# The MLP's residual u added on VectorE instead of by identity products on TensorE, and weights prepared two tiles ahead

**Profiler page.** One profiled execution on the slowest core, in us unless ns is written; L12 is line 12 of the kernel. 1 busy time (PEld: TensorE's weight loads), 2 busy tenths in 40 slices (PEclk: granted clock), 3 DMA queues, 4 the chain that ended last, 5 costly groups with the idle time before them and its releaser, 6 DMA issues. The chain is left out here.

```text
span 717.3 us, 11953 instructions
## 1 busy us (share of the span) xinstructions
PE 678.3 (95%) x3804; PEld 538.0 (75%) x3804; DVE 357.1 (50%) x829; ACT 392.7 (55%) x797; POOL 275.4 (38%) x245
## 2 busy tenths in 40 slices
PE   5899999999999989999999999999999899899986
PEld 3667667677676737888888888888888878788864
DVE  4778878778778736111121111211112768885671
ACT  3787777877777746323333333333334567666662
POOL 5445544455454021444544445444542013321210
PEclk9999999999999999999999999999999999999999
DMA  4213211122120792000000000000000000001102
GB/s 148 64 60 98 76 59 63 59 82 90 59 63 16 222 316 49 12 0 0 0 1 0 0 0 0 0 0 0 0 0 30 1 1 1 1 1 44 45 2 88
DMA packets 26875, 31.42 MB, mean 44 GB/s; under 512 B 9696, under 2 KB 20704, under 8 KB 26848
## 3 DMA queue, kind: packets, MB, share of 16 engines
q1 hardware_dynamic: 26848, 31.08, 13.8%
HBM read 26.75 MB, written 3.15 MB: 42 GB/s over the span
## 5 line engine op out<-in xcount | busy, mean ns | idle before, releaser
L910 DVE SCALAR_TENSOR_TENSOR hid_l<-psT,hid_h 128x512 fp32r<-128x512 f32 x48 | 33.2, 692 | 212.1 <-ACT hid_h L886 212.1
L443 ACT ACTIVATE probs<-psS,scale_bias 128x768 f32<-128x768 f32 x96 | 95.2, 992 | 37.7 <-DVE scale_bias L525 37.2
L934 POOL TENSOR_TENSOR w_l<-w_raw,w_h 128x512 fp32r<-128x512 f32 x48 | 62.0, 1291 | 134.5 <-ACT w_h L877 134.5
L515 DVE TENSOR_REDUCE negmax<-psS 128x1 f32<-128x768 f32 x96 | 91.6, 954 | 32.8 <-PE psS L350 28.8
L363 PE MATMUL psT<-ident,probs 128*128 128x128 f32 x576 | 83.5, 276 | 3.8 <-ACT pt L452 1.8
L877 ACT ACTIVATE w_h<-w_raw 128x512 fp32r (+1 forms) x48 | 30.3, 631 | 95.2 <-PE psS L843 95.2
L363 PEld LDWEIGHTS psT<-ident,probs 128*128 128x128 f32 x576 | 66.5, 141 | 20.6 <-issue 9.6
L349 PE MATMUL psS<-k_hh,q_lh 128*128 128x384 f32 x192 | 73.7, 384 | 7.2 <-ACT probs L443 2.8
L832 PE MATMUL psT<-x_h,w_h 128*128 x192 | 74.8, 390 | 0.7 <-DVEq L902 0.7
L832 PE MATMUL psT<-x_l,w_h 128*128 x192 | 74.8, 390 | 0.0
L832 PE MATMUL psT<-x_h,w_l 128*128 x192 | 74.8, 389 | 0.0
(11 more groups left out here) (192 smaller groups left out, 1388.3 us busy)
## 6 DMA issues: line engine op xcount, KB each, us to landing
raw<-qk SPq DMA_DIRECT2D x15, 768.0 KB, 4.6
w_raw<-w SPq DMA_DIRECT2D x16, 256.0 KB, 7.0
w_raw<-w SPq DMA_DIRECT2D x4, 1024.0 KB, 8.3
raw_v<-v_n SPq DMA_DIRECT2D x16, 192.0 KB, 2.3
out<-y_out SPq DMA_DIRECT2D x12, 256.0 KB, 2.0
raw<-qk SPq DMA_DIRECT2D x2, 384.0 KB, 3.4
q_hb<-bits SPq DMA_DIRECT2D x32, 18.0 KB
k_lb<-bits SPq DMA_DIRECT2D x32, 18.0 KB
```

What stands on the lines that cost most here:

```text
L443: nc.scalar.activation(probs[j % 3][:].rearrange("p (c n) -> p c n", c=2), psS[:, score_slot(p, j), :, 0:HALF], ACT.Exp, bias=scale_bias[: ...
L515: nc.vector.tensor_reduce(negmax[:, p, j:j + 1], psS[:, score_slot(p, j), :, 0:HALF], AXIS.XY, ALU.max, negate=True).then_inc(rowmax_ready, 1)
L934: nc.gpsimd.tensor_tensor(w2_l[s][:].rearrange("p a b -> p (a b)"), w2_raw[:, f, :], w2_h[s][:].rearrange("p a b -> p (a b)").bitcast(F32) ...
```

**Timings so far.**

| | before |
|---|---|
| median of 3 runs | 718.4 us |
| the profiled execution | 719.22 us |
| its span in the profile | 717.3 us |
| granted TensorE clock, share of full speed | 0.995 |
| TensorE (PE) busy | 678.3 us (95%), 3804 products |
| VectorE (DVE) busy | 357.1 us (50%) |
| ScalarE (ACT) busy | 392.7 us (55%) |
| GpSimd (POOL) busy | 275.4 us (38%) |
| first and last product of the MLP's blocks | 280.85 and about 548.4 us |

**Reference program.**

```python
def _moe_ref(x, U, V, w_ch1, w_ch2):
    xt = x.transpose(0, 2, 1)
    h = xt @ U @ V
    u = x + h.transpose(0, 2, 1)
    ch = np.maximum(u @ w_ch1, 0.0) @ w_ch2
    return (u + ch).astype(np.float32)
```

**Change tried.** The identity products are gone. GpSimd adds u_h and u_l into a new float32 tile u_full, one of its four parts in each of the tiles 0, 1, 14 and 15 of a block. The second products of the block's tile 0 open the sums (each bank waits until VectorE has added the block before out of it), those of tile 15 close them, and VectorE adds each bank of y to u_full. ScalarE and VectorE then split u_full, not the bank. The w1 parts are made two tiles ahead (tile f+2 in the buffer that tile f has just left) and the mixer's stage now makes those of tiles 0 and 1; the w2 parts stay one tile ahead, and are rounded after the relu as before. Steps 0 and 1 of a block stand outside the inner loop.

```diff
@@ mix_tokens
-                nc.scalar.activation(w1_h[:], w1_raw[:, 0, :, :], ACT.Copy)
+                for s in range(2):
+                    nc.scalar.activation(w1_h[s][:], w1_raw[:, s, :, :], ACT.Copy)
...
-                nc.gpsimd.tensor_tensor(w1_l[:], w1_raw[:, 0, :, :], w1_h[:].bitcast(F32), ALU.subtract)
+                for s in range(2):
+                    nc.gpsimd.tensor_tensor(w1_l[s][:], w1_raw[:, s, :, :], w1_h[s][:].bitcast(F32), ALU.subtract)
@@ channel_mlp
+        u_full = sb("u_full", [P, DT, TOK])
...
+        def around(f):
+
+            return f % FT if isinstance(f, int) else f
...
                 begin(n)
-                with eng.Fori(0, FT // 2 - 1) as k:
+                for s in range(2):
+                    step(n, s, s, False)
+                with eng.Fori(1, FT // 2 - 1) as k:
...
@@ TensorE
                     pe.wait_ge(hidden_done, g + 3)
+                    begins, ends = (isinstance(f, int) and f == at for at in (0, FT - 1))
                     for dt in range(DT):
-                        for w, h in ((w2_h, hid_h), (w2_h, hid_l), (w2_l, hid_h)):
-                            last = nc.tensor.matmul(y[dt], w[s][:, dt, :], h[s][:], start=False, stop=False)
+                        if begins:
+                            pe.wait_ge(y_added, DT * n + dt + 1)
+                        for m, (w, h) in enumerate(((w2_h, hid_h), (w2_h, hid_l), (w2_l, hid_h))):
+                            last = nc.tensor.matmul(y[dt], w[s][:, dt, :], h[s][:], start=(begins and m == 0),
+                                                    stop=(ends and m == 2))
+                        if ends and dt < DT - 1:
+                            last.then_inc(y_ready, 1)
                     last.then_inc(second_done, 1)
-
-                def residual(n, u, start):
-                    for dt in range(DT):
-                        last = nc.tensor.matmul(y[dt], con["ident_r"][:], u[:, dt, bass.ds(n * TOK, TOK)],
-                                                start=start, stop=not start)
-                        if not start:
-                            last.then_inc(y_ready, 1)
 
                 def begin(n):
                     first(n, 0, 0)
-                    pe.wait_ge(y_split, DT * (n + 1))
-                    residual(n, u_h, True)
...
-                run_tiles(pe, begin, step, lambda n: residual(n, u_l, False))
+                run_tiles(pe, begin, step, lambda n: None)
@@ ScalarE
                 def step(n, f, s, last):
                     g = FT * n + f
-                    nxt = 0 if last else f + 1
-                    round_first(g + 1, nxt, 1 - s)
                     act.wait_ge(first_done, g + 3)
                     act.wait_ge(second_done, g + 1)
                     nc.scalar.activation(hid_h[s][:], psT[:, s, 0:TOK], ACT.Relu).then_inc(relu_done, 1)
-                    round_second(g + 1, nxt, 1 - s)
+                    round_first(g + 2, around(f + 2), s)
+                    round_second(g + 1, around(f + 1), 1 - s)
 
                 def end(n):
                     for dt in range(DT):
-                        act.wait_ge(y_ready, DT * n + dt + 1)
-                        nc.scalar.activation(x_h[:, dt, bass.ds(n * TOK, TOK)], y[dt], ACT.Copy).then_inc(y_rounded, 1)
+                        act.wait_ge(y_added, DT * n + DT + dt + 1)
+                        nc.scalar.activation(x_h[:, dt, bass.ds(n * TOK, TOK)], u_full[:, dt, :], ACT.Copy).then_inc(y_rounded, 1)
@@ VectorE
                 def end(n):
-                    for dt in range(DT):
+                    def low(dt):
                         dve.wait_ge(y_rounded, DT * n + dt + 1)
                         at = (slice(None), dt, bass.ds(n * TOK, TOK))
-                        nc.vector.tensor_tensor(x_l[at], y[dt], x_h[at].bitcast(F32), ALU.subtract).then_inc(y_split, 1)
+                        nc.vector.tensor_tensor(x_l[at], u_full[:, dt, :], x_h[at].bitcast(F32),
+                                                ALU.subtract).then_inc(y_split, 1)
+
+                    for dt in range(DT):
+                        if dt < DT - 1:
+                            dve.wait_ge(y_ready, (DT - 1) * n + dt + 1)
+                        else:
+                            dve.wait_ge(second_done, FT * (n + 1) + 2)
+                        dve.wait_ge(u_joined, DT * n + dt + 1)
+                        nc.vector.tensor_tensor(u_full[:, dt, :], y[dt], u_full[:, dt, :], ALU.add).then_inc(y_added, 1)
+                        if dt >= 2:
+                            low(dt - 2)
+                    for dt in range(DT - 2, DT):
+                        low(dt)
@@ GpSimd
+                def join(n, dt):
+
+                    if dt == 0:
+                        pool.wait_ge(y_split, DT * (n + 1))
+                    at = (slice(None), dt, bass.ds(n * TOK, TOK))
+                    nc.gpsimd.tensor_tensor(u_full[:, dt, :], u_h[at].bitcast(F32), u_l[at].bitcast(F32),
+                                            ALU.add).then_inc(u_joined, 1)
+
                 def step(n, f, s, last):
                     g = FT * n + f
-                    nxt = 0 if last else f + 1
-                    low_first(g + 1, nxt, 1 - s)
-                    low_second(g + 1, nxt, 1 - s)
+                    low_first(g + 2, around(f + 2), s)
+                    if isinstance(f, int):
+                        join(n, f if f < 2 else f - FT + DT)
+                    low_second(g + 1, around(f + 1), 1 - s)
```

More of the change, by code:

```diff
@@ L702, in mix_tokens @@
         first_w_split = sem("first_w_split")
-        w1_h, w1_l, w2_h, w2_l = (parts[n][0] for n in ("w1_h", "w1_l", "w2_h", "w2_l"))
+        w1_h, w1_l = parts["w1_h"], parts["w1_l"]
+        w2_h, w2_l = parts["w2_h"][0], parts["w2_l"][0]
         banks = [psT[:, 0, :], psT[:, 1, :], psO[:, 0, :], psO[:, 1, :]]
@@ L793, in channel_mlp @@
         hidden_done = sem("hidden_done")
+        u_joined = sem("u_joined")
         y_ready = sem("y_ready")
+        y_added = sem("y_added")
         y_rounded = sem("y_rounded")
@@ L818, in _ @@
                     sp.sem_inc(weights_ready, CH)
-                sp.sem_inc(weights_ready, FT * (MLP_BLKS - 1) + 1)
+                sp.sem_inc(weights_ready, FT * (MLP_BLKS - 1) + 2)
                 load_expert_weights(sp)
@@ L886, in step @@
                     nc.scalar.activation(hid_h[s][:], psT[:, s, 0:TOK], ACT.Relu).then_inc(relu_done, 1)
-                    round_second(g + 1, nxt, 1 - s)
+                    round_first(g + 2, around(f + 2), s)
+                    round_second(g + 1, around(f + 1), 1 - s)
                 def end(n):
                     for dt in range(DT):
-                        act.wait_ge(y_ready, DT * n + dt + 1)
-                        nc.scalar.activation(x_h[:, dt, bass.ds(n * TOK, TOK)], y[dt], ACT.Copy).then_inc(y_rounded, 1)
-                act.sem_inc(w1_rounded, 1)
+                        act.wait_ge(y_added, DT * n + DT + dt + 1)
+                        nc.scalar.activation(x_h[:, dt, bass.ds(n * TOK, TOK)], u_full[:, dt, :], ACT.Copy).then_inc(y_rounded, 1)
+                act.sem_inc(w1_rounded, 2)
                 act.sem_inc(w2_rounded, 1)
@@ L905, in _ @@
                 dve.sem_inc(y_split, DT)
+                dve.sem_inc(y_added, DT)
                 def step(n, f, s, last):
@@ L936, in low_second @@
                                             ALU.subtract).then_inc(w2_split, 1)
+                def join(n, dt):
[4 more added lines that the diff above has]
+                                            ALU.add).then_inc(u_joined, 1)
                 def step(n, f, s, last):
                     g = FT * n + f
-                    nxt = 0 if last else f + 1
-                    low_first(g + 1, nxt, 1 - s)
-                    low_second(g + 1, nxt, 1 - s)
-                pool.sem_inc(w1_split, 1)
+                    low_first(g + 2, around(f + 2), s)
+                    if isinstance(f, int):
+                        join(n, f if f < 2 else f - FT + DT)
+                    low_second(g + 1, around(f + 1), 1 - s)
+                pool.sem_inc(w1_split, 2)
                 pool.sem_inc(w2_split, 1)
```

**Effect.** New time over old: 0.993, so faster.

The changed kernel takes 713.95 us (median of 4 runs, 712.54 to 714.81) against 718.88 us for the kernel before in the same comparison (4 runs, 716.94 to 719.72). The ratio is 0.993, with a 95% interval of 0.9906 to 0.9954, so 4.9 us less. A later comparison on one chip gave 713.54 against 718.12 us, ratio 0.9945 (0.9926 to 0.9963).

What follows compares the result with a forecast made beforehand. The prediction took TensorE, without idle time in the MLP's blocks, to bound the kernel. Savings of 4.2 us at two inner boundaries, 0.9 ahead of the first block and 0.2 at the end made 5.3 us: 713.1 us, range 711.5 to 715.0.

Steps and rivals of the forecast that it cites:

- The sum: Saving of the whole change: 4.2 us at inner boundaries, 0.9 ahead of the first block, 0.2 at the end; 5.3 us.
- An inner boundary costs 2.1 us: Between MLP blocks, identity products add 0.94 and 1.17 us to two TensorE steps; two boundaries give 4.2 us.
- 0.9 us ahead of the first block: At the MLP's start, removing the four identity products before the first block saves 0.9 us, estimated by the same step.
- The last four products give back only 0.2 us: At the MLP's end, TensorE finishes 0.9 us earlier, but VectorE's additions and subtractions end at 551.2, leaving 0.2 us.
- Added work hides: Inside blocks, GpSimd's additions fit its idle time and VectorE's start under the last tile's products; no cost in the sum.
- The feared case: At block boundaries, VectorE's eight operations delay the next hidden tile, idling TensorE some 4 us each: 723 us; slower, chance 0.02.
- The earlier rounding of the weights starts nothing sooner on the path: In the MLP, preparing weights earlier lets nothing on the path start sooner; no saving in the sum.
- The prediction's rule: In the MLP's gapless TensorE stretch, each removed product saves its own length, about 0.23 us, if other engines keep up.

**Why the prediction was right.**

**The main cause.** The time fell because identity products were taken out of a TensorE stream that had no gaps. From the first product of the MLP to its last second product the kernel before took 266.40 us and the changed one 261.04, while the way from there to the next stage fell from 4.54 to 4.06 us: 5.84 us. With the 24 products put back alone, into a bank that nobody reads, the first of these stretches was 265.96 us, so 4.92 of its 5.36 us come back with the products: 4.5 are the 20 that lie in it, at 0.227 us each, and 0.4 that they and their neighbours step a little slower, which stays unexplained. The stretch that is left is nearly the bare stream: the 1151 steps of its 1152 products, at the 2.49 us that eleven of them take at the first boundary, make 260.5 us.

**The forecast time and range** (713.1 us, 711.5 to 715.0; measured 713.95). The sum foresaw 5.3 us; the traces show 5.84 in the touched stretches, and the medians 4.9 and, in the later comparison, 4.6. So the terms were 0.5 us too small in sum. That the medians come nearer to the 5.3 than the traces do is luck: they are blurred by drops of the granted clock elsewhere, worth about 1.6 us each in the traces. The kernel before took 716.85 to 718.26 us in its six runs with a mean granted clock of 0.998, and 719.33 to 721.08 in the eight with 0.991 or less. At the same clock, 0.988 to 0.990, the two kernels are 6.0 us apart (medians 720.6 of 7 runs and 714.5 of 4, in part on different chips), near the 5.84 of the traces.

**"An inner boundary costs 2.1 us", and 0.9 us ahead of the first block.** Right. The two steps of the first boundary, 1.17 and 1.40 us, both became 0.23. These terms make 5.1 us against 5.36 measured. What was left out is small: the identity products and products beside the identity products also stepped a little slower (eleven steps took 2.54 us at the first boundary before, 2.49 after). The prediction read the whole 1.40 us as identity products; with the products put back and no wait the step was 1.16 us, so 0.24 of it was a wait for VectorE's last low part. It went away too, since the freed bank is now needed only a tile later.

**The last four products give back only 0.2 us.** Right in kind, undersized: 0.48. VectorE does end the stage now, 0.25 us after TensorE, but it ended 3.53 us after the last second product began, where 3.95 had been estimated. Its eight operations took 5.03 us from 539.92 on, where 8 x 0.65 make 5.2; the other 0.25 us must be an earlier start, which the prediction does not give. With u left out altogether this way took 3.60 us instead of 4.06, so VectorE's additions still hold back 0.46 us there.

**"Added work hides."** Right inside the blocks: with GpSimd's sums and VectorE's additions left out the stretch was 261.01 us, against 261.04. The feared case, a first hidden tile held back by VectorE, was 1.1 us away: the tile was ready at 371.89 and needed at 373.01.

**"The earlier rounding of the weights starts nothing sooner on the path."** This is the step that failed, though it cost the forecast nothing. It is true only while the identity products stand: with the new order of the weights alone the stretch from the MLP's first to its last second product stayed at 266.40 us. With the identity products gone and the weights one tile ahead, it took 265.37 us instead of 261.04, and the kernel 717.61 us against 719.93 for the kernel before beside it. At each boundary ScalarE rounded the weights of tile 1 only behind the block's last x_h, GpSimd's low part (1.58 us) came after that, and TensorE lost 1.9 us; another 0.5 us went at the MLP's start, behind the cast of wvg. The prediction's rule had the condition "as long as the other engines keep up", and it looked only at the work that was added. The weights' preparation, which was there all along, would not have kept up.

Its slack could have been read before. GpSimd's low part for tile 1 at the first boundary:

```profile
372.34 1.29 POOL L929 TENSOR_TENSOR w_l<-w_raw,w_h 128x512 fp32r<-128x512 f32 x1 [3.83 <-ACT w_h L873]
```

It ended at 373.63, and tile 1 began at 373.91, 0.28 us later. Counted from the start of the old block's last second product, tile 1 was due after 5.11 us before and after 2.95 in the changed kernel, 2.16 sooner. The chain of the weights hardly moved with the change of the sums: with the weights one tile ahead it ended 4.83 us after that product before, and 4.71 with u added on VectorE (366.70 to 371.41). So 0.28 us to spare became a wait of 1.8. The early weights are worth 4.3 of the 5.4 us, by not losing them. That the forecast held all the same is luck in this step: the early weights were part of the change, and the prediction gave no price for doing without them.

**What to carry to other kernels.**

Products that only copy or add something (an identity, a residual) cost a whole step each when TensorE is the only engine without gaps; move them to an engine with idle time, and then look which preparation had been hiding behind them, because its slack shrinks by about what you removed (here from 0.28 us to a wait of 1.8). Read that slack from the trace before, producer's end against consumer's start, at the first tile after each seam, not in the steady state. For a change under 1%, compare the stretches that it touches in the traces; they repeated to 0.03 us here, while medians moved by 1 to 2 us through stages that no edit touched.

**What the runs showed of the hardware.**

**The granted clock at a change of stage.** Between attention and mixer TensorE stands idle for 2.6 to 3.7 us before the mixer's first product. Behind that the granted clock sometimes fell to half of full speed, the 1.2 GHz level (0.50 from 266 to 268 us in the changed kernel's first trace), and sometimes stayed at full, 2.4 GHz. Windows of TensorE, 264.6 to 268.0 us (length, busy and instructions, granted clock, DMA share, GB/s), first the changed kernel in its first trace:

```profile
264.60:268.00 3.40, 3.40 (x17) 0.57 1.01 338
```

and in its second:

```profile
264.60:268.00 3.40, 3.40 (x25) 1.00 1.08 347
```

From the mixer's first product to the MLP's first product it took 16.19 us in the first and 14.55 us in the second (264.19 to 280.38, 264.51 to 279.06): 1.6 us for one and the same code. The low clock was there too in the kernel before and in the one with only the early weights (16.20 and 16.21 us), and not in the traces of the three other variants (14.58, 14.57, 14.55). The idle time alone doesn't tell them apart: 2.62 us ended at a low clock once and at full clock once, and 2.95 us at full clock. The Trainium skill, "TensorE: Matmul & The Clock Gate" (Part 1), says that idleness drops the array to half rate, and that the monitor runs freely, so that the same kernel meets the change at another point from run to run. These seven traces agree in kind: the same code met the half rate in one execution and not in another. How much idle time brings it they don't show.

The second trace of the changed kernel paid at another stage's start instead. Windows of TensorE behind the 2.34 us of idle time that end at 565.71:

```profile
565.80:569.20 3.40, 3.40 (x15) 0.61 0.03 7
569.20:572.60 3.40, 3.40 (x20) 0.88 0.00 0
```

The rest of the program, from the first product after the MLP's stage on, took 166.87 us in it, and 165.22 in the first trace, where the clock stayed at 1.00 there. So the two executions of the changed kernel came to nearly the same span (711.0 and 710.7 us) on different ways. The kernel with u added on VectorE but weights one tile ahead had a low clock at that stage too (0.73 from 569.2 to 572.6 us), and its rest took 166.81; in the four traces of the other variants and the kernel before, with none there, it took 165.2 to 166.2.

**A step of a float32r product.** 512 columns step at 0.227 us all through the MLP. The Trainium skill, "TensorE: Matmul & The Clock Gate" (Back-to-back issue gap), gives N/2.4 + 2.5 ns for an isolated product, 216 ns here, and 131 ns for a sustained stream; this case's step is 5% above the first, and no run here comes near the second.

**GpSimd beside VectorE.** GpSimd's subtraction of 128x512 took 1.29 us as a rule. In the kernel with u added on VectorE and the weights one tile ahead it took 1.58 us where VectorE was in the middle of a subtraction with both inputs in SBUF (started 369.83, VectorE busy until 370.28), and 1.82 us at the MLP's start in the same kernel, where VectorE's low part of wvg ran from 280.03 to 281.27:

```profile
280.03 1.24 DVE L940 TENSOR_TENSOR wvg_l<-wvg_raw,wvg_h 128x1040 fp32r<-128x1040 f32 x1 [2.18 <-ACT wvg_h L902]
...
280.60 1.82 POOL L948 TENSOR_TENSOR w_l<-w_raw,w_h 128x512 fp32r<-128x512 f32 x1 [12.13 <-ACT w_h L879]
```

The Trainium skill, "SBUF — State Buffer" (Who interferes with whom), says that a VectorE tensor_tensor with both inputs in SBUF contends with GpSimd's reads, and that the later one waits. The trace agrees in kind, and roughly in size: the overlaps are 0.45 and 0.67 us, the extra times a little less, 0.29 and 0.53. VectorE's additions of this change read one operand from PSUM, and in the changed kernel GpSimd's subtraction beside the first of them (started 366.01) kept to 1.31 us.
